# Top-k attention with a mixture of experts: the last twelve score tiles cut by VectorE, the last three products by GpSimd

### What is the reference?

```python
# q, k, v: (2, 8, 576, 64); top_k = 32
scores = scale * np.matmul(q, k.transpose(0, 1, 3, 2))
kth = np.partition(scores, -top_k, axis=-1)[..., -top_k:-top_k + 1]
scores = np.where(scores >= kth, scores, -1e9)
attn = np.exp(scores - np.max(scores, axis=-1, keepdims=True))
attn = attn / (np.sum(attn, axis=-1, keepdims=True) + 1e-09)
attn_out = np.matmul(attn, v)
# x = attn_out as (1152, 512); top-1 router over 8 experts, capacity 288 each
logits = x @ w_gate
expert_idx = np.argmax(logits, axis=1)          # gate_w: softmax at that index
# the tokens of each expert go to its slots in order, those over the capacity are dropped
h = np.maximum(np.einsum('ecd,edf->ecf', disp, w1), 0.0)   # 512 -> 1024
y = np.einsum('ecf,efd->ecd', h, w2)                       # 1024 -> 512
out[i] = gate_w[i] * y[expert_idx[i], pos[i]]
```

### What was edited?

`CUT` moves from the sixth tile from the end to the twelfth, so that twelve tiles take the late way. GpSimd makes the products `rest` of the last group too, and `push_down_last` goes. Two of the added cuts stand between VectorE's last searches, the others behind them; the last recheck and the cuts change places around the normalisation and the router's steps, and the schedule of GpSimd's masks ends at the new `CUT`.

```diff
-    CUT = ALL - 6
+    CUT = ALL - 12
...
-                if m < GROUPS - 1:
-                    push_down(3 * m)
-                    push_down(3 * m + 1)
-                due = 3 * (m - 3) if m <= ENDING + 1 else min(4 * (m - ENDING) + 3 * ENDING - 9, CUT - 1)
+                push_down(3 * m)
+                push_down(3 * m + 1)
+                due = 3 * (m - 3) if m <= ENDING + 1 else min(4 * (m - ENDING) + 3 * ENDING - 9, CUT - GROUPS + 1 + m, CUT)
                 if masked < due:
                     mask(masked)
-                if m < GROUPS - 1:
-                    push_down(3 * m + 2)
+                push_down(3 * m + 2)
...
-            def push_down_last():
-
-                for j in range(3):
-                    n = ALL - 3 + j
-                    dve.wait_ge(below_ready, n + 1)
-                    dve.wait_ge(next_done, n - 2)
-                    nc.vector.tensor_tensor(rest[:, j, :], below[:, j, :], score_tile(n), ALU.mult).then_inc(rest_ready, 1)
-
             def search_rest(m):
 
                 for j in range(3):
                     n = 3 * m + j
                     t = n % TILES
+                    if m == GROUPS - 1 and j > 0:
+                        late_cut(CUT + j - 1)
                     dve.wait_ge(rest_ready, n + 1)
...
-                if m == GROUPS:
-                    push_down_last()
                 if m > 0:
                     search_rest(m - 1)
                 if m == GROUPS:
                     recheck(CHECKS - 2, count_bad(CHECKS - 2))
+                    late_cut(CUT + 2)
...
+            late_cut(CUT + 3)
             normalise(PAIRS - 2, 0)
-            late_cut(CUT)
-            late_cut(CUT + 1)
+            late_cut(CUT + 4)
+            late_cut(CUT + 5)
+            recheck(CHECKS - 1, count_bad(CHECKS - 1))
+            late_cut(CUT + 6)
             normalise(PAIRS - 2, 1)
+            late_cut(CUT + 7)
             dve.wait_ge(consts_ready, 12)
             choose_experts(0)
-            late_cut(CUT + 2)
-            recheck(CHECKS - 1, count_bad(CHECKS - 1))
+            late_cut(CUT + 8)
             assign_slots(0)
-            late_cut(CUT + 3)
-            late_cut(CUT + 4)
-            late_cut(CUT + 5)
+            late_cut(CUT + 9)
+            late_cut(CUT + 10)
+            late_cut(CUT + 11)
             normalise(PAIRS - 1, 0)
```

### What does the profiler show before the change?

One profiled execution on the slowest core, in us unless ns is written; L12 is line 12 of the kernel. 1 busy time (PEld: TensorE's weight loads), 2 busy tenths in 40 slices (PEclk: granted clock), 3 DMA queues, 4 the chain that ended last, 5 costly groups with the idle time before them and its releaser, 6 DMA issues.

```text
span 439.0 us, 8795 instructions
## 1 busy us (share of the span) xinstructions
PE 390.4 (89%) x2813; PEld 338.8 (77%) x2813; DVE 288.2 (66%) x1409; ACT 238.4 (54%) x428; POOL 232.7 (53%) x225
## 2 busy tenths in 40 slices
PE   7867579789898898897989999999999999999993
PEld 6535358578687687786779889968999999999682
DVE  4999999999999999999999966502020202122110
ACT  3535477887897888888798894123212122131220
POOL 4334599789888898899899915302011101020310
PEclk9959769998999999999898999999999999999997
DMA  5330430060150230322100107969999776777400
GB/s 121 83 70 0 129 79 2 0 178 2 27 153 2 67 112 2 110 109 77 27 2 1 28 3 261 363 245 273 399 324 340 263 267 213 261 260 262 166 24 22
DMA packets 56355, 58.46 MB, mean 133 GB/s; under 512 B 37102, under 2 KB 37102, under 8 KB 56304
## 3 DMA queue, kind: packets, MB, share of 16 engines
q1 hardware_dynamic: 52912, 52.81, 38.4%
q0 software_dynamic: 2176, 4.73, 2.9%
q10 hardware_dynamic: 1216, 0.30, 0.3%
HBM read 45.99 MB, written 13.92 MB: 136 GB/s over the span
## 4 chain that ended last, share of the span: by engine, by line
PE 38%; POOL 4%; issue 3%; DVE 2%; ACT 2%; DMA 2%; SPq 0%; POOLq 0%; DVEq 0%; ACTq 0%
PE ps_s L976 14%; PE ps_s L994 11%; PE ps_o L737 4%; PE ps_t L707 2%; PE ps_o L951 2%; POOL probs L533 2%; PE ps_o L928 2%; DMA dispatched<-x,r_slot 1%; POOL rest L528 1%; PE ps_t L904 1%; ACT pT L1083 1%; PE ps_o L916 1%; DMA scores<-dispatched 1%; ACT probs L1065 1%; POOL dispatched L542 1%
## 5 line engine op out<-in xcount | busy, mean ns | idle before, releaser
L528 POOL TENSOR_TENSOR rest<-below,scores 128x576 f32<-128x576 f32 x69 | 96.1, 1409 | 39.3 <-DVE below L1279 39.3
L737 PE MATMUL ps_o<-v_aug,pT 128*128 128x128 f32 (+2 forms) x800 | 104.0, 281 | 0.0
L737 PEld LDWEIGHTS ps_o<-v_aug,pT 128*128 128x128 f32 (+1 forms) x800 | 97.2, 187 | 1.3 <-issue 1.3
L533 POOL TENSOR_TENSOR probs<-scores,probs 128x576 f32<-128x576 f32 x66 | 93.3, 1432 | 0.6 <-ACT probs L1059 0.6
L1180 ACT ACTIVATE scores<-ps_s 128x288 f32<-128x288 f32 x64 | 26.3, 410 | 100.1 <-PE ps_s L976 99.9
L1214 DVE MAX8 cand<-scores 128x8 f32<-128x96 f32 x432 | 72.1, 240 | 2.1 <-ACT scores L1033 2.1
L707 PE MATMUL ps_t<-ident,probs 128*128 128x128 f32 x360 | 55.7, 287 | 19.4 <-ACT pT L1083 12.6
L707 PEld LDWEIGHTS ps_t<-ident,probs 128*128 128x128 f32 x360 | 40.1, 145 | 34.5 <-issue 20.2
L976 PE MATMUL ps_s<-scores 128*128 128x188 f32 (+5 forms) x448 | 64.8, 302 | 0.0
L976 PEld LDWEIGHTS ps_s<-scores 128*128 128x128 f32 x448 | 62.8, 191 | 1.0 <-issue 0.7
L597 POOL DMA_INDIRECT out_dram<-yo,numbers x15 | 13.7, 917 | 92.4 <-DVE yo L1558 74.2
(11 more groups left out here) (166 smaller groups left out, 390.2 us busy)
## 6 DMA issues: line engine op xcount, KB each, us to landing
w_sb<-in_moe_w_dram SPq DMA_DIRECT2D x9, 2048.0 KB, 11.6
scores<-in_moe_w_dram SPq DMA_DIRECT2D x7, 2048.0 KB, 14.6
dispatched<-empty SPq DMA_DIRECT2D x18, 257.0 KB, 3.7
scores<-dispatched SPq DMA_DIRECT2D x21, 192.8 KB, 3.4
out_dram<-empty SPq DMA_DIRECT2D x9, 256.0 KB, 2.6
q_nat<-in_q_dram SPq DMA_DIRECT2D x16, 128.0 KB, 2.3
v_aug<-in_v_dram SPq DMA_DIRECT2D x16, 128.0 KB, 2.4
k_nat<-in_k_dram SPq DMA_DIRECT2D x14, 128.0 KB, 2.4
```

The lines of the kernel that those rows point to most:

```text
L528: nc.gpsimd.tensor_tensor(rest[:, n % 3, :], below[:, n % 3, :], score_tile(n), ALU.mult).then_inc(rest_ready, 1)
L533: nc.gpsimd.tensor_tensor(probs[:, n % PROBS, 0:S], score_tile(n), probs[:, n % PROBS, 0:S], ALU.subtract).then_inc(masked_ready, 1)
L737: last = nc.tensor.matmul(dst, lhs, v_aug[:, g % 2, c, h, 0:width], start=(c == 0), stop=(c == TT - 1))
```

### How fast was the old version?

| | |
|---|---|
| median of 3 runs | 440.61 us (440.53 to 443.17) |
| the profiled execution, its own time | 440.81 us |
| its span on the profile | 439.0 us |
| mean granted TensorE clock | 0.952 of full speed |
| TensorE matmul busy | 390.4 us (89%) |
| VectorE busy | 288.2 us (66%) |
| ScalarE busy | 238.4 us (54%) |
| GpSimd busy | 232.7 us (53%) |
| one product `rest` on GpSimd, mean of 69 | 1.409 us |
| one mask on GpSimd, mean of 66 | 1.432 us |
| one excess on ScalarE, mean of 66 | 0.773 us |

### What was expected?

The prediction took TensorE to set the pace in the last twelve tiles, with only its transposes' lateness to win: 1.0 us plus some 0.3 us. So 440.6 less 1.3 gave 439.3 us, range 437.7 to 441.0.

### Did it help?

Change in run time: +1.5%.

The changed kernel takes 448.03 us (median of 6 runs, 447.48 to 449.67), beside 441.21 us for the kernel before in the same comparison: the ratio is 1.0152, with a 95% interval of 1.0128 to 1.0175. It is about 6.8 us slower, where 1.3 us faster was forecast. The profiled execution took 448.50 us; its span is 446.8 us, against 439.0.

A forecast was written before the change was run, and what follows sets the result against it.

The forecast's parts named there:

- GpSimd has three masks less to make at that point and can start the first product near 244.6, so that the last one ends near 250.2: Last group: GpSimd makes three products at 1.41 us each, so the added cuts are made before TensorE asks for them.
- TensorE starves over several tiles for about 2 us net: Slower case: added cuts behind GpSimd's products run late after a late mask or pick; 442.6 us; over 1% slower: 0.04.
- VectorE should keep up: Last twelve tiles: six more cuts of 0.82 us replace three products, 5.03 us together, leaving VectorE's load nearly the same.
- 1.0 us is to be had: TensorE's late transposes, 255.17 to 261.49 us: 6.32 us against 5.3 at full pace; some 0.3 us more just before.
- the forecast's own three tiles: The three tiles from 255.17 to 261.49 us, which took 6.32 us and would take 5.3 at full pace.
- the 0.3% that I forecast: Whole kernel: the forecast gain of 1.3 us, from 440.6 to 439.3 us; chance of staying within 1%: 0.92.

### Why was the prediction wrong?

**The main cause.** GpSimd makes its masks group by group (72 tiles, in 24 groups of three). With the new cut the change also wrote a new bound into that schedule, `CUT - GROUPS + 1 + m`, and in the group before last it stops one tile short of the cut: the mask of tile 59, the last that GpSimd still makes, went from that group into the last one, behind the pick of the thresholds and two products `rest`. That mask is on TensorE's path. It started at 249.30 us, TensorE stood 5.63 us for it, and then ran for some 5 us at the lower clock. With this one mask put back and all else of the change kept, the kernel took 441.47 us beside 442.46 of the kernel before, a ratio of 0.9979 (0.9951 to 1.0006) in place of 1.0152.

**The step that failed: "GpSimd has three masks less to make at that point and can start the first product near 244.6, so that the last one ends near 250.2".** Less the 2 us by which VectorE was behind in that trace, the products began as said and the last ended 0.9 us later than said (246.58 to 253.09 us). But I counted masks and did not ask which tile each was for. One mask was left in that group, and I priced what it does to the products behind it, not what the products ahead do to it. Before, the transpose of tile 59 came at 245.24 us; no mask behind the pick, which began at 244.38, can be in time for that with 1.4 us for itself and 0.8 us for its exponential, let alone one behind two products of 1.4 us. A step-by-step table by tile (mask, exponential, transpose) would have shown it with the rows at hand.

**"TensorE starves over several tiles for about 2 us net" named a late mask, but by another path, with too small a chance and size.** I had it as bad luck (0.04 for slower by over 1%): a late mask would hold up the last product, that the added cuts behind it, and these TensorE. The cuts held up nothing; the mask kept TensorE from its own tile, and its lateness was fixed in the program order. Two things made it larger. The wait was 5.56 us over the spacing of before, in one piece. And the wait cost again after it had ended: the granted clock fell to 0.50, and the 25 matmuls behind took 5.5 us in place of 3.1. With the wait filled by 45 unused transposes, at a mask just as late, the same matmuls took 0.74 and 2.40 us and the kernel 446.22 us, about 2.6 us less by the ratios (1.0094 in place of 1.0152). With the mask ahead of the products but behind the pick, the wait was 2.55 us and the kernel took 444.93 us, a ratio of 1.0074: half the wait, half the loss.

**"VectorE should keep up" held for its cuts, with nothing to spare.** In the changed kernel no wait of TensorE's matmuls in the last twelve tiles is put down to one of VectorE's cuts; but TensorE is late there. With the mask back none is either, yet the chain of waits then runs through VectorE from 240.61 to 261.83 us, and TensorE stands 0.32 us for a router step of VectorE. With a later read of the bad flags added to that kernel, which held VectorE up, TensorE stood 0.65 us for a cut and 1.60 us for the router step. GpSimd's products in themselves were harmless, as expected: with that part of the change alone, the kernel took 443.45 us, a ratio of 1.0020 (0.9990 to 1.0050).

**"1.0 us is to be had" from late transposes was right in the place, and half of it was given back.** From the transpose of tile 60 to that of 65 both the changed kernel and the one with its mask back take 0.97 us less than before. But the mask-back kernel then takes 2.76 us from tile 65 to 66, where before it was 2.25: the router's rank products wait for VectorE, whose router steps now stand behind six more cuts and the last recheck, at which VectorE stands 1.00 us. From tile 60 to 66 it wins 0.46 us. Over the forecast's own three tiles (63 to 66) it takes 6.05 us and the changed kernel 5.44, where before it was 6.32 and 5.3 was forecast. All told, the kernel with its mask back is 0.21% faster than before, with an interval from 0.49% faster to 0.06% slower: the 0.3% that I forecast lies inside it, neither shown nor refuted.

**What I had left out, and what stays open.** The experts start on a different footing: from the transpose of tile 66 to the end, the changed kernel takes 1.07 us and the one with its mask back 1.05 us less than before. In the kernel before, TensorE's first rows of the second expert waited for the scatter's DMA (6.29 us to its landing) until 296.36 us, of which the profile counts 0.68 us as a wait; in the changed kernel that link isn't on the chain. This was seen, not tested. On the other side, VectorE stood 1.5 to 2.0 us near 136 us for the 0.5 KB DMA of the bad flags in all four traces with twelve late cuts and the read in its old place (the changed kernel, the two with the mask earlier, the one with the wait filled), and not in the two with six (the kernel before, and the one with GpSimd's products alone); near 78 us VectorE stood 1.25 to 1.71 us for it in all six. Near 136 us an instruction packet lay beside it each time. Whether the change brings this on, or whether one trace of each kernel shows it by chance, isn't settled: reading the flags later removed the wait but cost over 3 us by itself, on the kernel before (445.45 us) as on the changed one with its mask back (446.10 us); VectorE then stood 5.9 us in all behind six of the reads.

### What carries over to other kernels?

When a schedule's bound moves or a new one is written, follow the item at the bound: the last one before the cut may change its place in an engine's order even when there is less work in all. Check each moved item against the time at which its own consumer wants it, not against the engine's load. A single long gap on TensorE should be priced with the work behind it at the lower clock, here 2.4 us on top of 5.6.

### What did the runs show of the hardware?

TensorE's granted clock fell after these waits. After 5.63 us it was 0.50 to 0.52 from 252 to 258 us; after 2.55 us, in the kernel with the mask ahead of the products, it was 0.53 from 252 to 254 us; with the 5.63 us filled by transposes it was 1.00 from 247 to 258 us. It need not be one long wait: in the kernel before, after three waits of 0.63, 0.35 and 0.35 us between 229 and 235 us, it was 0.57 from 236 to 240 us (the granted clock stands third from the end of the row).

```profile
236.00:240.00 4.00, 4.00 (x23) 3.98 (x23) 3.79 (x24) 3.11 (x7) 4.00 (x4) 0.57 0.03 2
```

The Trainium skill, page "TensorE: Matmul & The Clock Gate", Part 1, says that the gate sets TensorE's clock by how busy the engine has been; the traces agree.

GpSimd and VectorE slow each other in passes of this kind. Beside a cut of VectorE the changed kernel's mask at 249.30 us took 1.91 us, where the one at 242.32, with no cut beside it, took 1.41; and the cuts beside GpSimd's passes took 1.24 and 1.28 us, where one with no such pass beside it took 0.82:

```profile
248.71 1.24 DVE L1287 SCALAR_TENSOR_TENSOR probs<-scores,thr,probs 128x576 f32<-128x576 f32 x1
...
250.55 1.28 DVE L1287 SCALAR_TENSOR_TENSOR probs<-scores,thr,probs 128x576 f32<-128x576 f32 x1
...
254.74 0.82 DVE L1287 SCALAR_TENSOR_TENSOR probs<-scores,thr,probs 128x576 f32<-128x576 f32 x1 [0.69 <-DVE worst L1293]
```

The Trainium skill, page "SBUF — State Buffer", section "Who interferes with whom", says that a VectorE instruction with two SBUF inputs contends with a GpSimd instruction that reads SBUF; these rows agree. So do the last three products in the kernel before, which VectorE made: they took 5.03 us, and the three masks of GpSimd beside them 5.18, where three masks just ahead took 4.17.
